# First tile of a chunked attention with two feed-forward layers: q and k turned on TensorE, maxima ahead of sums, first feature blocks in plain fp32

## The diff under test

- In the first tile q and k are loaded as rows of tokens, two transfers for each where there were four. TensorE turns them by the identity into two PSUM banks (`flipped`), and ScalarE copies them to `qt` and `kt`.
- VectorE takes maximum and subtraction of a unit ahead of the sums of the unit before; the probabilities have three buffers for that.
- The first two blocks of features of the first tile multiply unrounded x (`x_raw`) with unrounded weights in fp32, one matmul for each instead of three. The weights of part 0 are rounded and cut last. Rounding and cutting x stays, for the blocks after.
- The queries of the fourth unit are issued ahead of the values of the second; the weight parts are loaded in the order 0, 2, 1, 3, ... and cut in the order 2, 1, 3, ..., 0.
- Other numbers of warming transposes, in another bank.

```diff
+    W1_LOADS = [0, 2, 1, *range(3, F1)]
+    W1_CUTS = [2, 1, *range(3, F1), 0]
+    W1_FIRST = 3
+        x_raw = place("x_raw", [P, UNITS, COLS], F32, at + 2 * 2 * KB)
-        PROB_AHEAD = (tmp2, tmp1)
+        PROB_AHEAD = (tmp2, tmp1, tmp0)
+        flipped = [acc[3], hb[1]]
...
-            for i in range(SLICES):
-                head, features = 2 * n + SQ * i // D, slice(SQ * i % D, SQ * i % D + SQ)
-                engine.dma_start(dst[SQ * i:SQ * i + SQ, :].rearrange("r (g d) -> r g d", d=SQ),
-                                 of_tile(src)[0, 0, head][:, features].rearrange("(g r) d -> r g d", r=SQ)
-                                 ).then_inc((k_loaded_first if keys else q_loaded_first)[n], 32)
+            for h2 in range(2):
+                engine.dma_start(dst.rearrange("p (g h d) -> p g h d", h=2, d=D)[:, :, h2, :],
+                                 of_tile(src)[0, 0, 2 * n + h2].rearrange("(g p) d -> p g d", p=P)
+                                 ).then_inc((k_loaded_first if keys else q_loaded_first)[n], 16)
...
@@ sync
             load_first(sp, 2, False)
+            load_first(sp, 3, False)
             load_v_first(1)
-            load_first(sp, 3, False)
...
@@ gpsimd
-            pool.wait_ge(q_loaded_first[1], QK_UNIT // 2)
-            load_w1(0)
-            pool.wait_ge(q_loaded_first[2], QK_UNIT // 2)
-            load_w1(1)
-            load_w1(2)
-            pool.wait_ge(q_loaded_first[3], QK_UNIT // 2)
-            load_w1(3)
+            pool.wait_ge(q_loaded_first[2], QK_FIRST)
+            pool.wait_ge(k_loaded_first[2], QK_FIRST)
+            load_w1(W1_LOADS[0])
+            pool.wait_ge(q_loaded_first[3], QK_FIRST)
+            pool.wait_ge(k_loaded_first[3], QK_FIRST)
+            load_w1(W1_LOADS[1])
+            load_w1(W1_LOADS[2])
+            pool.wait_ge(v_loaded_first[3], V_UNIT)
+            load_w1(W1_LOADS[3])
...
@@ tensor
+            def flip_q(n):
+                if n > 0:
+                    pe.wait_ge(qk_turned, 2 * n - 1)
+                pe.wait_ge(q_loaded_first[n], QK_FIRST)
+                for i in range(SUBS):
+                    mm = nc.tensor.transpose(flipped[0][:, block_of(i)], q_of(n)[:, block_of(i)], ident[:, :])
+                mm.then_inc(qk_flipped, 1)
...
             def first_hidden(f, c):
-                if c == 0:
-                    pe.wait_ge(w1_lo, 1)
-                pe.wait_ge(x_lo, c + 1)
-                mm = hidden_block(0, f, c)
+                if f == c == 0:
+                    pe.wait_ge(w1_loaded[0], 16)
+                pe.wait_ge(x_copied, c + 1)
+                w = w1_raw[0][:, 0, 1, W2 * c + P * f:W2 * c + P * f + P]
+                mm = nc.tensor.matmul(hb[f][:, :], w, x_raw[:, c, :], start=c == 0, stop=c == DC - 1)
...
-            for n in range(UNITS):
-                if n + 1 < UNITS:
-                    before_score(n + 1, ahead=True)
-                    score(n + 1)
...
+            keep_warm(15)
+            flip_q(0)
+            flip_k(0)
+            flip_q(1)
+            score_ahead(0)
+            flip_k(1)
+            flip_q(2)
+            flip_k(2)
+            score_ahead(1)
+            keep_warm(8)
+            score_ahead(2)
+            flip_q(3)
+            flip_k(3)
+            keep_warm(3)
+            turn_probs_ahead(0)
+            keep_warm(4)
+            weigh_ahead(0)
+            score_ahead(3)
+            first_hidden(0, 0)
+            turn_probs_ahead(1)
+            first_hidden(1, 0)
+            weigh_ahead(1)
+            first_hidden(0, 1)
+            turn_probs_ahead(2)
+            first_hidden(1, 1)
+            weigh_ahead(2)
+            turn_probs_ahead(3)
+            first_hidden(0, 2)
+            weigh_ahead(3)
+            first_hidden(1, 2)
+            first_hidden(0, 3)
+            first_hidden(1, 3)
+            pe.wait_ge(x_lo, UNITS)
...
@@ scalar
+            def evac_qk(n):
+                if n > 0:
+                    act.wait_ge(scores, n)
+                for i, (dst, bank) in enumerate(((qt, flipped[0]), (kt, flipped[1]))):
+                    act.wait_ge(qk_flipped, 2 * n + i + 1)
+                    nc.scalar.activation(dst[:, :], bank[:, :], ACT.Copy).then_inc(qk_turned, 1)
...
+            evac_qk(0)
+            evac_qk(1)
             exps(0, PROB_AHEAD[0])
+            evac_qk(2)
+            exps(1, PROB_AHEAD[1])
+            evac_qk(3)
+            evac_pt_ahead(0)
+            exps(2, PROB_AHEAD[2])
+            copy_x(0)
+            round_x(0)
+            evac_pt_ahead(1)
+            exps(3, PROB_AHEAD[0])
+            copy_x(1)
+            round_w1(W1_CUTS[0])
+            evac_pt_ahead(2)
+            round_x(1)
+            copy_x(2)
+            evac_pt_ahead(3)
+            round_x(2)
+            copy_x(3)
+            round_x(3)
+            round_w1(W1_CUTS[1])
...
@@ vector
-            turn_qk(0, 0, True)
             shift(0, PROB_AHEAD[0], True)
+            shift(1, PROB_AHEAD[1], True)
+            normalize(0, PROB_AHEAD[0])
+            shift(2, PROB_AHEAD[2], True)
+            normalize(1, PROB_AHEAD[1])
+            shift(3, PROB_AHEAD[0], True)
+            normalize(2, PROB_AHEAD[2])
+            normalize(3, PROB_AHEAD[0])
+            cut_x_ahead(0)
+            cut_x_ahead(1)
+            cut_w1(W1_CUTS[0])
+            cut_x_ahead(2)
+            cut_x_ahead(3)
+            cut_w1(W1_CUTS[1])
```

More of the change, by code:

```diff
@@ L72, in chunk_attention_two_ffn @@
     BUILD_AT = 2
-    W1_FIRST = UNITS
+    W1_LOADS = [0, 2, 1, *range(3, F1)]
+    W1_CUTS = [2, 1, *range(3, F1), 0]
+    W1_FIRST = 3
     ROW = [(kind, f + lag) for f in range(F1) for kind, lag in (("H", LAG), ("O", 0))]
@@ L206, in chunk_attention_two_ffn @@
         qk_turned = sem("qk_turned")
+        qk_flipped = sem("qk_flipped")
         scores = sem("scores")
@@ L211, in chunk_attention_two_ffn @@
         attn = sem("attn")
-        x_hi, x_lo = sem("x_hi"), sem("x_lo")
+        x_copied, x_hi, x_lo = sem("x_copied"), sem("x_hi"), sem("x_lo")
         w1_loaded = [sem(f"w1_{part}_loaded{g}") for g in range(G1) for part in ("in", "out")]
@@ L243, in chunk_attention_two_ffn @@
         counted = lambda n: not (isinstance(n, int) and n == 0)
-        QK_UNIT, V_UNIT = 32 * 2 * SLICES, 32 * 2
+        QK_UNIT, V_UNIT, QK_FIRST = 32 * 2 * SLICES, 32 * 2, 16 * 2
         loads = lambda unit, n, c: unit // 2 * (n - UNITS - c % 2) + unit
         OUTS = 16 * 2 * SUBS
+        w1_cut = lambda part: W1_CUTS.index(part) + 1
         def q_of(n):
@@ L414, in _ @@
                                     pattern=[[-1, P]], channel_multiplier=1).then_inc(ready, 1)
-            pool.wait_ge(k_loaded_first[0], QK_UNIT // 2)
+            pool.wait_ge(k_loaded_first[0], QK_FIRST)
             load_first(pool, 2, True)
             load_first(pool, 3, True)
-            pool.wait_ge(q_loaded_first[1], QK_UNIT // 2)
-            load_w1(0)
-            pool.wait_ge(q_loaded_first[2], QK_UNIT // 2)
-            load_w1(1)
-            load_w1(2)
-            pool.wait_ge(q_loaded_first[3], QK_UNIT // 2)
-            load_w1(3)
-            for i in range(W1_FIRST, 2 * G1):
+            pool.wait_ge(q_loaded_first[2], QK_FIRST)
[7 more added lines that the diff above has]
+            load_w1(W1_LOADS[3])
+            for i in range(UNITS, 2 * G1):
                 pool.wait_ge(w1_loaded[i - 2], 16)
-                load_w1(i)
+                load_w1(W1_LOADS[i])
             pool.wait_ge(w1_lo, 2 * G1)
@@ L544, in turn_probs_ahead @@
             def turn_probs_ahead(n):
-                prob = PROB_AHEAD[n % 2]
+                prob = PROB_AHEAD[n % len(PROB_AHEAD)]
                 pe.wait_ge(probs, n + 1)
@@ L561, in before_weigh @@
                 if counted(n):
-                    pe.wait_ge(x_lo, n)
+                    pe.wait_ge(x_copied if ahead else x_lo, n)
             def weigh(n, c, ahead=False):
@@ L580, in hidden @@
                     pe.wait_ge(x_lo, UNITS * (t + 2))
+                    if not counted(t):
+                        pe.wait_ge(w1_lo, w1_cut(0))
                 elif f % 2 == 0 and f < F1:
-                    pe.wait_ge(w1_lo, f + 1)
+                    pe.wait_ge(w1_lo, w1_cut(f))
                 pe.wait_ge(h_relu, F1 * t + f + 1)
@@ L592, in output1 @@
                 if f % 2 == 0:
-                    pe.wait_ge(w1_lo, f + 2)
+                    pe.wait_ge(w1_lo, w1_cut(f + 1))
                 if f == 0 and counted(t):
@@ L635, in keep_warm @@
                 for i in range(count):
-                    nc.tensor.transpose(acc[3][:, block_of(i % SUBS)], ident[:, :], ident[:, :])
+                    nc.tensor.transpose(hb[0][:, block_of(i % SUBS)], ident[:, :], ident[:, :])
             pe.wait_ge(ready, 2)
[L639 to L642, removed]
-            def first_hidden(f, c):
-                if c == 0:
-                    pe.wait_ge(w1_lo, 1)
-                pe.wait_ge(x_lo, c + 1)
-                mm = hidden_block(0, f, c)
```

(87 more changed lines are left out.)

## What the kernel has to compute

```python
# q, k, v: (8 batches, 8 heads, 576 tokens, 64); chunk = 64
scores = scale * q_c @ k_c.T            # inside each chunk of 64 tokens
scores = scores - max(scores, -1)
attn = exp(scores); attn = attn / (sum(attn, -1) + 1e-9)
x = (attn @ v_c) -> (4608 tokens, 512)
h = maximum(x @ w_in, 0); x = (h * h) @ w_out                 # 2048 features
g = x @ w_gate; y = (g / (1 + exp(-g)) * (x @ w_val)) @ w_out2 # 1536 features
```

## The kernel as it stood

| | |
|---|---|
| time, median of 3 | 1680.91 us |
| profiled execution's own time | 1680.11 us |
| its span | 1678.6 us |
| TensorE busy | 1666.0 us (99%) |
| TensorE weight load busy | 1372.3 us (82%) |
| VectorE busy | 869.2 us (52%) |
| ScalarE busy | 536.3 us (32%) |
| GpSimd busy | 409.4 us (24%) |
| chain that ended last | TensorE 98%, SyncE's queue 1% |
| granted clock, mean | 0.999 |

### Profiler output for the unedited kernel

How to read it: one execution, slowest core, us unless ns; L and a number is a source line. 1 busy time by engine, 2 the same in 40 slices (tenths; PEclk the granted TensorE clock), 3 DMA queues, 4 the chain that set the end, 5 groups by cost and what they waited for, 6 DMA issues and landing times.

```text
span 1678.6 us, 26095 instructions
## 1 busy us (share of the span) xinstructions
PE 1666.0 (99%) x9554; PEld 1372.3 (82%) x9554; DVE 869.2 (52%) x1386; ACT 536.3 (32%) x856; POOL 409.4 (24%) x686
## 2 busy tenths in 40 slices
PE   7999999999999999999999999999999999999999
PEld 6888888888888888888888888888888888888887
DVE  6773536455553635361224455565556565565552
ACT  4543333333333333333332221232213222232112
POOL 3127766666676610000500010011001010000000
PEclk9999999999999999999999999999999999999999
DMA  9633444344444522113234565526553565426521
GB/s 213 144 67 107 110 117 118 108 107 120 101 110 117 119 57 41 47 21 125 101 92 131 181 180 145 157 72 207 149 157 88 171 175 155 128 77 176 155 71 50
DMA packets 263774, 200.01 MB, mean 119 GB/s; under 512 B 198496, under 2 KB 198496, under 8 KB 261600
## 3 DMA queue, kind: packets, MB, share of 16 engines
q1 hardware_dynamic: 240800, 132.17, 31.4%
q0 software_dynamic: 17472, 57.17, 10.6%
q10 hardware_dynamic: 5376, 8.91, 1.4%
HBM read 155.19 MB, written 42.99 MB: 118 GB/s over the span
## 4 chain that ended last, share of the span: by engine, by line
PE 98%; SPq 1%; DMA 0%; DVE 0%; ACT 0%; issue 0%; ACTq 0%
PE acc L522 41%; PE hb L522 39%; PE ab L522 16%; PE ab L540 1%; PE ab L568 1%; SPq L262 1%; DMA q_first<-in_q 0%; SPq L346 0%; PE acc L551 0%; ACT tmp L795 0%; DVE qt L961 0%; ACT hid L798 0%; PE acc L568 0%; DVE kt L961 0%; ACT tmp L792 0%
## 5 line engine op out<-in xcount | busy, mean ns | idle before, releaser
L522 PE MATMUL hb<-x,w 128*128 128x512 f32 x1728 | 418.0, 390 | 2.8 <-DVE w L965 1.9
L522 PE MATMUL acc<-hid,w 128*128 128x512 f32 x1728 | 419.3, 392 | 0.0
L522 PEld LDWEIGHTS hb<-x,w 128*128 128x128 f32 x1728 | 323.8, 188 | 72.0 <-DVE w L965 2.5
L522 PEld LDWEIGHTS acc<-hid,w 128*128 128x128 f32 x1728 | 321.8, 188 | 68.0
L1015 DVE TENSOR_TENSOR hid<-tmp,hid 128x512 fp32r<-128x512 f32 x144 | 106.5, 739 | 385.3 <-ACT hid L798 384.4
L522 PE MATMUL acc<-w,hid 128*128 128x512 f32 x1296 | 303.6, 389 | 0.0
L522 PEld LDWEIGHTS acc<-w,hid 128*128 128x128 f32 x1296 | 243.3, 188 | 50.5
L522 PE MATMUL hb<-xc,w_slot 128*128 128x512 f32 x1008 | 246.2, 389 | 0.1
L522 PE MATMUL ab<-xc,w_slot 128*128 128x512 f32 x1008 | 246.0, 389 | 0.0
L522 PEld LDWEIGHTS hb<-xc,w_slot 128*128 128x128 f32 x1008 | 189.0, 188 | 40.0 <-issue 0.9
L522 PEld LDWEIGHTS ab<-xc,w_slot 128*128 128x128 f32 x1008 | 189.2, 188 | 39.3
(11 more groups left out here) (108 smaller groups left out, 1345.7 us busy)
## 6 DMA issues: line engine op xcount, KB each, us to landing
w_slot<-sums SPq DMA_DIRECT2D x384, 256.0 KB, 2.8
sums<-cut_out POOLq DMA_DIRECT2D x96, 256.0 KB, 3.0
vn<-in_v SPq DMA_DIRECT2D x136, 64.0 KB, 2.7
mid<-y_raw ACTq DMA_DIRECT2D x8, 1024.0 KB, 4.0
b_raw<-mid POOLq DMA_DIRECT2D x4, 2048.0 KB, 8.8
out<-y_out POOLq DMA_DIRECT2D x64, 128.0 KB, 2.8
qn<-in_q SPq DMA_DIRECT2D x120, 64.0 KB
kn<-in_k SPq DMA_DIRECT2D x112, 64.0 KB
```

What stands on the lines that cost most here:

```text
L522: mm = nc.tensor.matmul(dst, stat[a], mov[b], start=first and i == 0, stop=last and i == 2, skip_group_check=more)
```

## Measured

The edit hardly moved the run time (-0.2%).

The kernel after takes 1677.07 us (median of 20 runs, 1676.22 to 1678.94) beside 1680.49 us for the kernel before (20 runs): ratio 0.998, 95% interval 0.9974 to 0.9987, that is 3.4 us less. The time lies inside the forecast range (1669 to 1679.5), but the forecast gain, 6.6 us, was nearly twice the measured one.

What follows compares the result with a forecast made beforehand. TensorE was taken as the limit from first probabilities at about 12.5 us: 17 us for four units less scores made, plus 1.5 us waits, ends the first ReLU near 30 us, not 36.9; all gain kept, 1674.3 us (1669 to 1679.5).

Steps and rivals of the forecast that it cites:

- TensorE's full load keeps what the head gains: After the head: TensorE is full from about 40 us on, nothing changes there, so the whole gain stays.
- The front: Start of the first tile: first scores end at 7 us, first probabilities at about 12.5 us, TensorE the limit from there.
- 6.9 us forecast at the ReLU: End of the first feature block's ReLU in the first tile: about 30 us instead of 36.9.
- the sum: First probabilities to first ReLU: 4.2 us per unit, 17 us for four less scores already made, 1.5 us copy waits.
- One fp32 block: First two feature blocks on TensorE: 0.7 to 0.9 us for each plain fp32 block, against 0.96 us for three rounded products.
- the scores of about one unit as made already: TensorE from the first probabilities on: scores already made come off the 17 us for four units; scores take 0.69 us each.
- The wait for the fourth unit's queries: Head of the kernel before: these queries land 7.6 us after issue, at 23.0 us, one of two things making it long.
- the halved number of transfers: Loads of q and k in the head: the change halves their number; no separate size given.
- The low clock: TensorE in the old head: busy 2.48 of the 4 us up to 24 us, then a granted clock of 0.77.

## Review

### Why the prediction was right in direction and twice too large

**Main cause.** TensorE is full from the first tile's third block on, but for one wait, so a kernel is faster by what it starts its regular work earlier. The second tile's first scores start at 42.73 us instead of 46.00, and the rest takes 1632.7 us instead of 1632.6. The gain is made between the first tile's second scores and the ReLU of its first feature block, in 20.89 us instead of 25.42: TensorE waits there 1.7 us instead of 5.9 (1.91 for the cut of the first weights and 1.89 for keys turned late on VectorE, of the old waits), and the low clock behind those waits is gone. Two things at least are needed for it.

The first is the number of transfers that carry the first tile's q and k. With each of them split in two again, layout and work left as they are, the kernel takes 1680.1 us, ratio 1.0 to the kernel before (0.9991 to 1.0009), and the second tile's first scores come at 45.73 us. What is lost is lost at the front: the second scores start at 13.80 us (11.21 with the fewer transfers, 10.89 in the kernel before), since TensorE waits 2.60 us for the third unit's queries. Behind them the stretch takes 21.32 us, still 4.1 us less than in the kernel before. So the halved number does not make the gain; it lets a front in which TensorE turns q and k reach the second scores hardly later than the old one, by 0.3 us. Turning on TensorE takes q and k as rows of tokens, which two transfers can bring; the layout for VectorE's 32x32 squares was loaded with four. The second is plain fp32: with three rounded products for the first two blocks the kernel takes 1688.27 us, in an order of TensorE's work that was made for the fp32 blocks. Plain fp32 and the new order of the q loads on the kernel before, with four transfers each and the turns on VectorE, took 1680.34 us (ratio 1.0006, 0.9997 to 1.0015); the stretch took 23.57 us, and TensorE waited 2.33 us in it for the second values.

**That TensorE's full load keeps what the head gains** was right, but for one piece. The forecast had TensorE's busy time full from about 40 us on and said that the whole gain stays. Of 4.2 us at the first ReLU (36.31 to 32.10) 0.94 us was given back before the second tile's scores: with part 0 of the weights left to the end, one more rounding (1.0 us) and cut stand ahead of the third hidden block's ReLU, and VectorE turns the next q and k later: TensorE waits 1.24 us for that, and waited 0.29 us in the kernel before. With all cuts one place later that distance was 9.67 us, as before (9.69), instead of 10.63. It is no free microsecond: the kernel then took 1684.79 us, since TensorE waited twice for a cut later, 5.3 us in all, with the clock lower behind each wait.

**The front was mis-sized, and this is the step that failed.** The forecast had the first scores end at 7 us and the first probabilities at 12.5 us, and TensorE the limit from there. The scores ended at 9.0 us (8.1 in the kernel before) and the probabilities came at 15.15 us, 2.65 us late and later than in the kernel before (12.6 us). What the forecast left out is TensorE's own order. It puts the turn of the second unit's q ahead of the first scores, where it waits 0.84 us for the transfer, and that of the third unit's ahead of the second scores, with another 0.61 us. With the scores put ahead of those turns the first ReLU started 1.23 us earlier in the trace; the time, 1676.12 us, ratio 0.9978 to the kernel before, is not clear of that of the kernel after (0.9980). And it has the third unit's scores and the fourth unit's two turns ahead of the first probabilities, so that these do not set the start at all. With each unit's maximum behind the sums of the unit before, they were ready at 12.38 us, as forecast, and TensorE turned them at 15.85 us, 4.30 us behind the second scores; in the kernel after it is 4.31 us. The way of q and k through TensorE and ScalarE is in it as well: the first two turns took 1.06 and 1.04 us (0.63 later on) and two copies 0.60 us each; how much that adds against two transposes on VectorE was not measured by itself. 6.9 us forecast at the ReLU, less 2.65, less 0.94, is the 3.3 us by which the second tile's first scores come earlier.

**From the first probabilities on the sum was right, in part by luck**: 17.5 us forecast to the end of the first ReLU and 17.5 us measured (15.15 to 32.68). Its terms were not. One fp32 block takes 1.06 us of the chain between other work, and 0.95 us where three follow one another (2.84 us), for which the forecast had 0.7 to 0.9; three rounded products take 0.90 us. Over the seven blocks up to the first ReLU that is about 1.6 us more than at 0.8 us each. On the other side the forecast took off the scores of about one unit as made already, where three units' scores (0.69 us each) stood ahead of the first probabilities. That is about 1.3 us too little taken off, so the two errors nearly cancel. TensorE is the limit there, as forecast; VectorE has room, so the maximum ahead of the sums shows no gain: without it second scores and ReLU lie 20.89 us apart, as with it. The Trainium skill, FP8 and Floating Point Precision, TensorE Precision Notes, says that true FP32 makes four passes through the array; the trace agrees that it costs more than three products, by a factor of 1.18 (1.06 against 0.90 us) rather than 4/3. Plain fp32 saves no time in TensorE's own work. What it saves is waiting: with the three rounded products back in the new kernel, TensorE waited 7.8 us for roundings and cuts on its way.

**The wait for the fourth unit's queries was real and was the wrong thing to count.** It stood in the chain with 7.6 us. With those queries alone issued earlier, in the kernel before, they landed 6 us sooner and the time was 1680.06 us, ratio 0.9998 (0.9989 to 1.0007). The wait for the cut of the first weights stood just ahead of it and stayed (1.9 us, then 2.1), one for the values pushed behind the queries (1.1 us) came in its place, and the clock fell to 0.66. In the new kernel, with the same order undone, the distance from the second scores to the second tile's first scores was the same 31.52 us. The forecast named the halved number of transfers in one clause and gave it no price; without it the whole gain is gone.

**The low clock** is gone, as the sum assumed. In the kernel before TensorE was busy for 2.48 of the 4 us up to 24 us and then had a granted clock of 0.77, a mix of 1.2 and 2.4 GHz; in the new kernel it is 1.00 in every stretch of 4 us up to 80 us. The six kernels in which TensorE had a wait of 2.1 to 3.3 us in its first 130 us had it again; with the transfers split it was 0.57 from 12 to 16 us, after 1.43 us of work in the 4 us before, and four turns took 0.99 us instead of 0.63. So a wait's price there was more than its length.

What stays open: how the gain divides between the shorter q and k issues themselves and the values and weights that move up behind them on the same queues; how the faster stretch divides between the turns taken off VectorE and the plain fp32 blocks; what it does that GpSimd's queue now holds the first weights back until both queries and keys of the third unit are there; and whether the split transfers would cost less with the scores ahead of the turns. None of these was tried.

### What to carry to other kernels

While a kernel fills, count the transfers on each issuing queue: here those of q and k took 0.5 to 0.6 us each to issue, at 64 KB as at 128 KB, and everything behind them in the queue is late by as much. A wait in the chain is worth at most the distance to the next one, so look for what stands just behind it before its length goes into a sum. When an engine's order is fixed, put nothing that waits for a transfer ahead of work that is ready, and read the start of a stretch from the engine that limits it: an input that is ready early changes nothing while other work stands ahead of it.

### What the runs showed that was not expected

- From 8 to 12 us the DMA engines were not the limit: with twice as many transfers of q and k they moved 213 GB/s from 8 to 12 us at a busy share of 0.87, and with half as many 276 GB/s at 1.09. Rows of 128 bytes instead of 256 added 0.4 us in the trace, no more than kernels with equal loads differ by. Later the engines count as well: with plain fp32 on the kernel before, the weighing of the second values began 5.4 us behind their last issue, with the engines moving about 320 GB/s. The Trainium skill, Trainium Kernel Development and Optimization, Key Constraints, has all queues run on the same DMA engines, so that issuing from several "only saves the sequencer's issue time"; here that issue time is the limit in those 4 us, 0.5 us for each transfer on SyncE's queue.
- One part of the weights cut one place later cost 2.66 us of waiting and 1.5 us of low clock (4.37 instead of 2.88 us for 12 products), twice, with the second tile's first scores 1.1 us earlier. A lead in the first tile that looks like waste carried the rest of it.
